# K loaded dense and spread by GpSimd, V loaded as 64-key blocks, in a fused attention and mixture-of-experts kernel

## The edit

K is laid out densely in DRAM, one row of 160 keys per pair and tile (128 tokens, 24 of halo, 8 of memory) instead of four windows of 64 keys, and a tile's Q and K come in one transfer to 128 partitions, 576 KB instead of 768. GpSimd builds the block diagonal of K for each tile from it, by four multiplies with a column that is 1 in one half of the partitions and 0 in the other, into two buffers in turn, and does so between its scatters. V comes in one transfer to 128 partitions of the same 520 KB, its rows padded in DRAM to a pitch of 4608 bytes; it is no block diagonal any more, and the 16 output matmuls of 128 rows and 130 columns per tile become 32 of 64 rows and 65 columns, even and odd heads into different PSUM banks. The zeros of the buffers are no longer set.

```diff
--- before.py
+++ after.py
@@ -55,8 +55,10 @@
 SCATTER_LAG = TPB + 5
 X_BUFS = 2 * TPB
 Q_COLS = PAIRS * P
-K_COLS = PAIRS * CPT * KEYS
+K_ROW = P + HALO + MEM
+K_COLS = PAIRS * K_ROW
 V_COLS = CPT * PAIRS * (HD + 1)
+V_PITCH = -(-V_COLS // 128) * 128
 
 
 class Chain:
@@ -127,8 +129,10 @@
             return ctx.enter_context(nc.semaphore(name))
 
 
-        qk_in = [sb(f"qk_in{j}", [P, K_COLS + Q_COLS + K_COLS]) for j in range(NBUF)]
-        v_win = [sb(f"v_win{j}", [P, 2, V_COLS]) for j in range(NBUF)]
+        qk_in = [sb(f"qk_in{j}", [P, Q_COLS + K_COLS]) for j in range(NBUF)]
+        k_diag = [sb(f"k_diag{j}", [P, 2, PAIRS, CPT, KEYS]) for j in range(2)]
+        half = sb("half", [P, 2])
+        v_win = [sb(f"v_win{j}", [P, V_COLS]) for j in range(NBUF)]
         shifted = [sb(f"shifted{j}", [P, HEADS, KEYS]) for j in range(2)]
         probs = [sb(f"probs{j}", [P, HEADS, KEYS]) for j in range(2)]
         probsT = [sb(f"probsT{j}", [P, PAIRS, P]) for j in range(2)]
@@ -204,7 +208,7 @@
         psO = pb("psO", [P, 2, BANK])
         OC = 2 * (HD + 1)
         scores = [psS[j][:, :].rearrange("p (h k) -> p h k", h=HEADS) for j in range(2)]
-        outs = psO[:, :, 0:2 * OC].rearrange("p b (h d) -> p b h d", h=HEADS // 2)
+        outs = psO[:, :, 0:2 * OC].rearrange("p b (r d) -> p b r d", r=PAIRS)
 
         lg_ps = psG[:, 0:TPB * E]
         rk_ps = psK[:, 0:TPB * E]
@@ -225,28 +229,22 @@
         slots_ready = sem("slots_ready")
         scattered = [sem(f"scattered{n}") for n in range(X_BUFS)]
         setup, warmed = sem("setup"), sem("warmed")
-        zeros_set = [sem(f"zeros_set{n}") for n in range(2)]
+        halves_ready, k_copied = sem("halves_ready"), sem("k_copied")
         counted, tables = sem("counted"), sem("tables")
         pads_ready, pads_written = sem("pads_ready"), sem("pads_written")
         ranks_known = sem("ranks_known")
         block = ctx.enter_context(nc.Block())
 
         def k_of(g, r, c):
-
-            whole = qk_in[g % NBUF][:, :]
-            return bass.AP(whole.tensor, whole.offset + KEYS * (CPT * r + c), [whole.ap[0], [K_COLS + Q_COLS, 2], [1, KEYS]])
+            return k_diag[g % 2][:, :, r, c, :]
 
         def q_of(g, r, c):
-            at = K_COLS + P * r + CHUNK * c
+            at = P * r + CHUNK * c
             return qk_in[g % NBUF][:, at:at + CHUNK]
 
-        def v_of(g, r, c):
+        def v_of(g, r, odd, c):
             at = (HD + 1) * (PAIRS * c + r)
-            return v_win[g % NBUF][:, :, at:at + HD + 1]
-
-        def empty_halves(j):
-            return (qk_in[j][HD:P, 0:K_COLS], qk_in[j][0:HD, K_COLS + Q_COLS:2 * K_COLS + Q_COLS],
-                    v_win[j][HD:P, 0, :], v_win[j][0:HD, 1, :])
+            return v_win[g % NBUF][HD * odd:HD * odd + HD, at:at + HD + 1]
 
         @block.sync
         def _(sp):
@@ -254,12 +252,11 @@
                 j = g % NBUF
                 if g >= NBUF:
                     sp.wait_ge(scored, g - NBUF + 1)
-                sp.dma_start(qk_in[j][0:HD, 0:K_COLS + Q_COLS], qk[g, 0:HD]).then_inc(qk_loaded[j], 16)
-                sp.dma_start(qk_in[j][HD:P, K_COLS:2 * K_COLS + Q_COLS], qk[g, HD:P]).then_inc(qk_loaded[j], 16)
+                    sp.wait_ge(k_copied, 4 * (g - NBUF + 1))
+                sp.dma_start(qk_in[j][:, :], qk[g]).then_inc(qk_loaded[j], 16)
                 if g >= NBUF:
                     sp.wait_ge(summed, g - NBUF + 1)
-                sp.dma_start(v_win[j][0:HD, 0, :], v[g, 0:HD]).then_inc(v_loaded[j], 16)
-                sp.dma_start(v_win[j][HD:P, 1, :], v[g, HD:P]).then_inc(v_loaded[j], 16)
+                sp.dma_start(v_win[j][:, :], v[g, :, 0:V_COLS]).then_inc(v_loaded[j], 16)
 
             sp.wait_ge(pool_consts, 3)
             sp.dma_start(xs[SPARE:SPARE + P, :], zeros[:, :]).then_inc(pads_written, 16)
@@ -272,6 +269,12 @@
 
         @block.gpsimd
         def _(pool):
+            nc.gpsimd.memset(half[:, :], 1.0).then_inc(halves_ready, 1)
+            pool.wait_ge(halves_ready, 1)
+            nc.gpsimd.affine_select(out=half[:, 0:1], in_=half[:, 0:1], compare_op=ALU.is_gt, fill=0.0, base=HD,
+                                    pattern=[[0, 1]], channel_multiplier=-1).then_inc(halves_ready, 1)
+            nc.gpsimd.affine_select(out=half[:, 1:2], in_=half[:, 1:2], compare_op=ALU.is_ge, fill=0.0, base=-HD,
+                                    pattern=[[0, 1]], channel_multiplier=1).then_inc(halves_ready, 1)
             nc.gpsimd.memset(ident[:, :], 0.0).then_inc(pool_consts, 1)
             nc.gpsimd.memset(ones[:, :], 1.0).then_inc(pool_consts, 1)
             nc.gpsimd.memset(zeros[:, :], 0.0).then_inc(pool_consts, 1)
@@ -293,12 +296,6 @@
             nc.gpsimd.iota(expert_id[:, :, :], [[0, E], [1, E]], base=0, channel_multiplier=0,
                            allow_small_or_imprecise_dtypes=True).then_inc(pool_consts, 1)
 
-            pool.wait_ge(pool_consts, 11)
-            for j in range(2, NBUF):
-                for n, half in enumerate(empty_halves(j)):
-                    nc.gpsimd.memset(half, 0.0).then_inc(zeros_set[1], 1)
-                    pool.wait_ge(zeros_set[1], 4 * (j - 2) + n + 1)
-
             def scatter(b):
                 pool.wait_ge(slots_ready, b + 1)
                 for t in range(TPB):
@@ -307,8 +304,26 @@
                         out=xs[:, :], out_offset=bass.IndirectOffsetOnAxis(ap=slot_now[:, g:g + 1], axis=0),
                         in_=x[:, g % X_BUFS, :], in_offset=None).then_inc(scattered[g % X_BUFS], 16)
 
-            for b in range(BATCH):
-                scatter(b)
+            def windows(g):
+
+                j = g % NBUF
+                pool.wait_ge(qk_loaded[j], 16 * (g // NBUF + 1))
+                if g >= 2:
+                    pool.wait_ge(scored, g - 1)
+                k_cols = qk_in[j][:, Q_COLS:Q_COLS + K_COLS]
+                dense = k_cols.ap[0]
+                tokens = bass.AP(k_cols.tensor, k_cols.offset, [dense, [K_ROW, PAIRS], [CHUNK, CPT], [1, WIN]])
+                memory = bass.AP(k_cols.tensor, k_cols.offset + P + HALO, [dense, [K_ROW, PAIRS], [0, CPT], [1, MEM]])
+                for n in range(2):
+                    nc.gpsimd.tensor_scalar(k_diag[g % 2][:, n, :, :, 0:WIN], tokens, half[:, n:n + 1], None, ALU.mult).then_inc(k_copied, 1)
+                    nc.gpsimd.tensor_scalar(k_diag[g % 2][:, n, :, :, WIN:KEYS], memory, half[:, n:n + 1], None, ALU.mult).then_inc(k_copied, 1)
+
+            pool.wait_ge(halves_ready, 3)
+            for g in range(N_TILES):
+                windows(g)
+                if g >= SCATTER_LAG and (g - SCATTER_LAG) % TPB == 0:
+                    scatter((g - SCATTER_LAG) // TPB)
+            scatter(BATCH - 1)
             for n in range(X_BUFS):
                 pool.wait_ge(scattered[n], 16 * (N_TILES // X_BUFS))
 
@@ -319,9 +334,8 @@
             def score(g):
 
                 j, use = g % NBUF, g // NBUF
-                if g < NBUF:
-                    pe.wait_ge(zeros_set[g // 2], 4 * (g % 2 + 1))
-                pe.wait_ge(qk_loaded[j], 32 * (use + 1))
+                pe.wait_ge(qk_loaded[j], 16 * (use + 1))
+                pe.wait_ge(k_copied, 4 * (g + 1))
                 if g >= 2:
                     pe.wait_ge(shifted_ready, g - 1)
                 for r in range(PAIRS):
@@ -363,14 +377,16 @@
             def outputs(g):
 
                 j, use = g % NBUF, g // NBUF
-                pe.wait_ge(v_loaded[j], 32 * (use + 1))
+                pe.wait_ge(v_loaded[j], 16 * (use + 1))
                 if g >= 1:
                     pe.wait_ge(x_ready, g)
                 pe.wait_ge(probsT_ready, g + 1)
                 for r in range(PAIRS):
-                    for c in range(CPT):
-                        last = nc.tensor.matmul(psO[CHUNK * c:CHUNK * c + CHUNK, r // 2, OC * (r % 2):OC * (r % 2) + OC],
-                                                probsT[g % 2][:, r, CHUNK * c:CHUNK * c + CHUNK], v_of(g, r, c), start=True, stop=True)
+                    for odd in range(2):
+                        for c in range(CPT):
+                            last = nc.tensor.matmul(psO[CHUNK * c:CHUNK * c + CHUNK, odd, (HD + 1) * r:(HD + 1) * r + HD + 1],
+                                                    probsT[g % 2][HD * odd:HD * odd + HD, r, CHUNK * c:CHUNK * c + CHUNK],
+                                                    v_of(g, r, odd, c), start=True, stop=True)
                 last.then_inc(summed, 1)
 
             def ranks(b):
@@ -458,9 +474,6 @@
 
             s = Chain(dve, setup)
             s.link(nc.vector.memset(warm[:, :], 0.0))
-            for j in range(2):
-                for half in empty_halves(j):
-                    nc.vector.memset(half, 0.0).then_inc(zeros_set[0], 1)
             s.link(nc.vector.memset(chosen[:, :, :], 0.0))
             s.link(nc.vector.memset(scan_keep[:, :, :], 1.0))
             s.link(nc.vector.memset(scan_keep[:, :, 0], 0.0))
@@ -498,7 +511,7 @@
             def sums(g):
```

(15 more changed lines are left out.)

## What the kernel has to compute

```python
B, H, S, D = q.shape                     # 4, 8, 768, 64
chunk, left_ctx, right_ctx = (32, 16, 8)
for c in range(nc):
    q_c = q[:, :, c_start:c_end]
    k_ctx = k[:, :, max(0, c_start - 16):min(S, c_end + 8)]
    v_ctx = v[:, :, max(0, c_start - 16):min(S, c_end + 8)]
    k_full = np.concatenate([mem_k, k_ctx], axis=2)      # 64 keys: 8 + 56
    v_full = np.concatenate([mem_v, v_ctx], axis=2)
    scores = scale * np.matmul(q_c, k_full.transpose(0, 1, 3, 2))
    a = np.exp(scores - np.max(scores, axis=-1, keepdims=True))
    a = a / (np.sum(a, axis=-1, keepdims=True) + 1e-09)
    out[:, :, c_start:c_end] = np.matmul(a, v_full)
# x = out as (3072, 512); then the experts: relu(x @ w1[e]) @ w2[e] times its gate weight,
# with e the best expert of each token; then elu(x @ w_in) @ w_out
```

## The kernel as it stood

| what | before |
|---|---|
| median of 3 executions | 1091.1 us (1086.04 to 1096.28) |
| the profiled execution, its span | 1093.02 us, 1091.4 us |
| mean granted TensorE clock | 0.956 |
| PE, DVE, ACT, POOL busy | 1005.6, 460.2, 258.8, 182.1 us |
| DMA in all | 90.41 MB, mean 83 GB/s |
| 30 to 60 us: PE busy, granted clock, DMA share, GB/s | 23.63, 0.88, 1.03, 236 |
| 60 to 90 us | 26.68, 0.78, 1.03, 298 |
| 90 to 120 us | 26.79, 0.83, 1.03, 280 |
| 120 to 150 us | 22.87, 0.97, 0.64, 204 |
| 150 to 180 us (between attention and experts) | 7.68, 0.50, 0.74, 261 |

### One profiled run, no edit

How to read it: one execution, slowest core, us unless ns; L and a number is a source line. 1 busy time by engine, 2 the same in 40 slices (tenths; PEclk the granted TensorE clock), 3 DMA queues, 4 the chain that set the end, 5 groups by cost and what they waited for, 6 DMA issues and landing times.

```text
span 1091.4 us, 16546 instructions
## 1 busy us (share of the span) xinstructions
PE 1005.6 (92%) x5930; PEld 823.9 (75%) x5931; DVE 460.2 (42%) x793; ACT 258.8 (24%) x407; POOL 182.1 (17%) x133
## 2 busy tenths in 40 slices
PE   5788935899999999997499999999999999999998
PEld 4677834788888888886388888888878888888886
DVE  6444663212212222211665454554545545455444
ACT  2223314122211221121122222222222222222221
POOL 3020240677100540000930100100100010000000
PEclk9878976999999999999699999999999999999999
DMA  9999955433411241110310110110001011001000
GB/s 213 235 263 292 293 197 190 178 131 132 160 44 46 84 149 48 38 48 22 113 39 1 39 39 1 39 40 1 12 28 39 1 39 39 1 1 39 1 1 38
DMA packets 30836, 90.41 MB, mean 83 GB/s; under 512 B 4928, under 2 KB 4928, under 8 KB 30784
## 3 DMA queue, kind: packets, MB, share of 16 engines
q1 hardware_dynamic: 15888, 46.61, 15.6%
q0 software_dynamic: 9216, 33.03, 8.9%
q10 hardware_dynamic: 5680, 10.01, 2.4%
HBM read 66.31 MB, written 23.33 MB: 82 GB/s over the span
## 4 chain that ended last, share of the span: by engine, by line
PE 50%; DVE 1%; DMA 0%; issue 0%; ACT 0%; POOL 0%; POOLq 0%
PE psA L1078 8%; PE psA L1079 8%; PE psR L1093 8%; PE psA L1080 8%; PE psR L1092 8%; PE psR L1094 8%; PE psG L1067 1%; DVE gx L1148 1%; DVE g L1173 0%; DMA gx<-ys,slot_all 0%; DVE gxl L1152 0%; POOL gx L1035 0%; DVE g L1170 0%; DVE g L1175 0%; DVE staging L1161 0%
## 5 line engine op out<-in xcount | busy, mean ns | idle before, releaser
L1078 PE MATMUL psA<-gxh,W 128*128 128x512 f32 x384 | 154.8, 403 | 4.4 <-DVE g L1175 2.9
L1080 PE MATMUL psA<-gxh,W 128*128 128x512 f32 x384 | 152.8, 398 | 0.9 <-issue 0.9
L1079 PE MATMUL psA<-gxl,W 128*128 128x512 f32 x384 | 153.3, 399 | 0.0
L1092 PE MATMUL psR<-W,gh 128*128 128x512 f32 x384 | 152.1, 396 | 0.0
L1093 PE MATMUL psR<-W,gh 128*128 128x512 f32 x384 | 152.0, 396 | 0.0
L1094 PE MATMUL psR<-W,gl 128*128 128x512 f32 x384 | 151.9, 396 | 0.0
L1129 ACT ACTIVATE g<-g 128x512 f32<-128x512 f32 x96 | 60.7, 632 | 293.3 <-DVE g L1170 293.3
L1170 DVE TENSOR_SCALAR g<-psA 128x512 f32<-128x512 f32 x96 | 66.3, 691 | 134.9 <-PE psA L1080 134.5
L814 PE MATMUL psH<-W,xh 128*128 x216 | 89.8, 416 | 7.0 <-DVE xl L923 3.5
L1177 DVE TENSOR_TENSOR gl<-g,gh 128x512 fp32r<-128x512 f32 x96 | 66.6, 694 | 67.0 <-ACT gh L1131 67.0
L885 ACT ACTIVATE h<-psH 128x512 f32<-128x512 f32 x54 | 32.3, 598 | 249.9 <-PE psH L816 249.9
(11 more groups left out here) (162 smaller groups left out, 1299.6 us busy)
## 6 DMA issues: line engine op xcount, KB each, us to landing
qk_in<-in_qk SPq DMA_DIRECT2D x48, 384.0 KB, 12.7
v_win<-in_v SPq DMA_DIRECT2D x48, 260.0 KB, 11.2
staging<-in_moe_w POOLq DMA_DIRECT2D x10, 1024.0 KB, 5.8
rows<-xs SPq DMA_DIRECT2D x28, 256.0 KB, 2.6
ys<-y ACTq DMA_DIRECT2D x26, 256.0 KB, 2.0
out<-staging SPq DMA_DIRECT2D x24, 256.0 KB, 2.0
staging<-in_moe_w_in POOLq DMA_DIRECT2D x4, 1024.0 KB, 6.2
staging<-in_moe_w_out POOLq DMA_DIRECT2D x4, 1024.0 KB, 5.8
```

Of the source, the lines that this page charges most:

```text
L1078: nc.tensor.matmul(psA[f % 2][:, :], w_in_at(0, kk, f), xh[j][:, kk, :], start=(kk == 0), stop=False)
L1079: nc.tensor.matmul(psA[f % 2][:, :], w_in_at(0, kk, f), xl[j][:, kk, :], start=False, stop=False)
L1080: last = nc.tensor.matmul(psA[f % 2][:, :], w_in_at(1, kk, f), xh[j][:, kk, :], start=False, stop=(kk == KD - 1))
L1092: nc.tensor.matmul(psR[t][:, :], gh[f % 4][:, rows], w_out_at(0, f), start=(f == 0), stop=False)
```

## Forecast, written ahead of the run

Loads bound the attention stage before; TensorE was expected to take over. Terms: -19 (loads, TensorE) + 14 (stalls) + 6 (low clock) = +1 us, 20 lower with free outputs; weighted about -4, 1087 us, range 1070 to 1105.

## On the chip

New time over old: 1.0369, so slower.

The changed kernel took 1131.96 us (median, 1128.38 to 1133.48) against 1091.14 us: a ratio of 1.0369, 95% interval 1.0315 to 1.0424. It is 41 us slower, and outside the range that was forecast.

The account below looks back on a forecast made before the run.

Parts of the forecast that it names:

- The price of the spread: Attention stage, GpSimd: its four multiplies per tile take about 2.3 us, at 1908 ns for 2048 columns, which fits.
- The wait behind the scatters: Attention stage: K waits behind six scatters, about 7 us of stall, twice, plus some 3 us each at TensorE's low clock.
- The relief of the loads: Attention stage, loads: 1.12 MB per tile instead of 1.32, 4.7 us at the same rate, 19 us less in all.
- The hope that the rate might rise: Attention stage, loads: the rate may rise to 335 GB/s, as weight loads to 128 partitions scale, 3.4 us per tile.
- The forecast of 19 us less in the stage: Attention stage: TensorE takes over as the bound, 4.7 us per tile instead of 5.5, if the clock stays up.
- The output matmuls: Attention stage, TensorE: twice the passes of half the columns cost nothing to 0.9 us more per tile, nearer the upper end.
- The strongest way to the slower side: Attention stage: outputs cost 0.9 us (1.8 at low clock), stalls keep the clock low two tiles each; ends near 1105 us.

## Afterwards

### Why the prediction was wrong

The prediction forecast 1087 us, 4 us less than before; measured were 1131.96 us, 41 us more. The main cause is GpSimd's spread of K: it takes 6.17 us per tile, 148 of the 168.4 us through which GpSimd holds the attention stage, in which it has no gaps but those at the scatters. With its multiplies made multiplies by constants (which fills the zero blocks with keys too) an 896-column one took 936 ns instead of 2530, the stage's last counting matmul started at 135.9 us instead of 191.0, and the kernel took 1076.87 us, one time.

- **The price of the spread was the step that failed.** The forecast put it at about 2.3 us per tile, less than the 4.7 us that it expected a tile to take, so that it would hide. The rate was taken from GpSimd's multiply in the expert stage, 1908 ns for 2048 columns, 0.93 ns per column; the row itself gives 1.9 us for the tile's 2048 columns, and the other 0.4 have no row. That multiply is one by constants; the change multiplies by a column in memory. Such a multiply took 2530 ns for 896 columns, 2.8 ns per column, and 608 ns for 128. With contiguous columns and the same scalar from memory it was still 2515 ns. So the spread took 6.17 us per tile, more than the 5.5 us that the loads had needed, and took over as the bound. Against the loads' pace that is 24 x 0.67 = 16 us.
- **The wait behind the scatters was the right mechanism, and its sum was right by luck.** The forecast was two stalls of about 7 us plus 3 us each for the low clock of TensorE after the idle stretch, 20 us in all. No K was spread for 10.4 and 9.9 us, 20.3 in all, but they are made up otherwise: six scatters of about 1.27 us, and 2.5 to 2.8 us ahead of them in which GpSimd waited for the slots, which the forecast left out. The low clock did come (the scores behind the second stall took 1.94 us instead of 1.08), but TensorE was not on the path and it cost nothing there.
- **The start** gives the rest of the 40 us: 16 + 20 = 36, and the first scores start at 11.5 us instead of 7.4, since GpSimd needs 6.4 us for the first tile. From the last tile's scores to the end of the stage nothing changed (16.1 and 16.2 us).
- **The relief of the loads was right but worth nothing here.** A tile loads 1.12 MB instead of 1.32. The hope that the rate might rise, to an estimated 335 GB/s at full engines, came true as well: between 50 and 60 us 150 GB/s took a share of 0.44, which scales to 341 GB/s, where 239 GB/s had taken 1.03. Its worth shows once GpSimd is out of the way: with the spread copied by ScalarE and VectorE the kernel took 1072.55 us, a ratio of 0.9847, and with the spread left out 1069.04 us. The forecast of 19 us less in the stage from the loads and TensorE was near in its sum, 21.2 us (its end moved from 150.9 to 129.7 us), but not in its terms: a tile took TensorE 3.6 us at the full clock instead of the forecast 4.7, and pauses and the low clock used up much of the difference.
- **The output matmuls were priced on the wrong side.** The forecast was between nothing and 0.9 us more per tile at the full clock, nearer the upper end. They took 0.86 us instead of 1.09, and 1.19 instead of 1.96 at the low clock: 64 passes of half the rows and half the columns are shorter than 32 whole ones.
- **A cost that was not seen at all** did not show in the changed kernel. With the V part alone on the kernel before, the time was 1109.0 us, 18 to 20 us more, and TensorE paused where it waits for no other engine, inside groups of matmuls too, for up to 6.45 us. Only cutting the 16 output matmuls per tile in two by columns, with the loads untouched, gave 1110.97 us and 29.8 us of such pauses (before: 7.6); with the same instructions and the loads cut to a quarter 4.2 us of them were left. The queues show packets of instructions on the same DMA engines as the tiles. That instructions wait there behind the loads fits all of these; no view shows the wait itself. In the changed kernel the engines are not full, and V's part is neither loss nor gain there (1128.95 us without it, 1131.96 with it).
- **The strongest way to the slower side was named with the wrong cause.** It blamed the output matmuls and the low clock for 1105 us. GpSimd's rate, the one new cost on an engine that had been nearly idle in this stage, had no rival price.

### What to carry to other kernels

Take an elementwise price from a row of the same engine with the same kind of operands: here one row with a constant scalar underpriced the same operation with a scalar from memory by 2.7 times, and turned 2.3 us per tile into 6.2. In a kernel like this one, before moving per-tile work to an engine that also issues scatters, add its whole cycle, waits for the scatters' inputs included, and compare it with the time that the loop takes per tile. Blocks whose zeros can stand are better filled by copies, on whichever engines have room. Where loads keep the DMA engines full, count a kernel's TensorE instructions as well as its bytes: the same doubled output matmuls cost 18 to 20 us with the engines full and nothing that could be measured with slack.

### What was not expected of the hardware

- GpSimd's multiply of 128 x 896 float32 took 2530 ns with its scalar read from memory, 2515 ns with contiguous columns as well, and 936 ns with constants; at 128 columns 608, 594 and 298 ns.
- TensorE paused for up to 6.45 us inside a group of matmuls while the loads filled the DMA engines (V's part alone on the kernel before). With the output matmuls cut in two the pauses summed to 29.8 us over the stage with full loads, and to 4.2 us with a quarter of the bytes and the same instructions. They are not gone with some slack: at a share of 0.78 (spread on ScalarE and VectorE) there were 8.9 us, none longer than 2.15.
- At the full clock 32 float32 matmuls of 64 rows and 65 columns took 0.86 us, 16 of 128 rows and 130 columns 1.09 us, and 32 of 128 rows and 65 columns 1.17 us; at the low clock 1.19, 1.96 and 1.98 us.
- The queues moved 269 GB/s at a share of 0.78 when all loads went to 128 partitions (between 20 and 60 us, spread on ScalarE and VectorE), 238 at 0.88 when V's went to 64, and 235 at 1.03 when all went to 64. Issuing the two halves from two queues gave 217 GB/s at 0.99. Why a transfer to 64 partitions moves less for the same share no run here shows.
